# Attention, router and two expert layers in one launch: the first pair's values pooled part by part and sent through DRAM before the second half of the queries

### Which function is being tuned?

```python
# B, H, S, D = 8, 8, 576, 64; N = 4608 tokens, 512 wide; E = 8 experts, F = 1024
k_p = k.reshape(B, H, 72, 8, D).mean(axis=3)
v_p = v.reshape(B, H, 72, 8, D).mean(axis=3)
scores = scale * q @ k_p.T ; scores -= max
attn = exp(scores) / (sum(exp(scores)) + 1e-09)
x = (attn @ v_p), laid out as tokens x (heads * D)
# layer 1: two experts of eight for each token, by noisy logits
noisy = x @ w_gate + log1p(exp(x @ w_noise)) * noise
x = sum over the top 2 of weight * (relu(x @ w1[e]) @ w2[e])
# layer 2: one expert for each token, weighted by softmax and sigmoid gates
x = gate_w * sigmoid(x @ w_output_gate)[e] * (relu(x @ w1b[e]) @ w2b[e])
```

### What was edited?

VectorE reduces the first pair's values right behind its keys, and both part by part, each part through all three additions; TensorE transposes a part of the keys when it is reduced, with filler between. The round of the first values through DRAM is queued on SyncE ahead of the second half of the first queries, which also waits for the first half. The gates are loaded by SyncE behind the values and laid out by GpSimd (before: by ScalarE). The two batches' values are transposed in step -3 in two PSUM banks and gated in step -2 (before: both in step -1, one behind the other in one bank); `vpT` has two buffers. The tails of the first queries are loaded behind the second pair's keys. The noise is loaded behind the last pair's values (before: between the second pair's queries and its values). The filler ahead of the keys is 18 matmuls long, where it was 44.

```diff
...
-WARM_UP = 44
+WARM_UP = 18
...
-        vpT = put("vpT", [P, KC, SP])
+        vpT = put("vpT", [P, 2, KC, SP])
...
                 else:
-                    sp.wait_ge(v0_ready, 1)
+                    sp.wait_ge(v0_ready, CUT)
...
             parts_in(0, 0)
             parts_in(0, 1)
+            for g, o in ((w_gate, 0), (w_noise, E)):
+                sp.dma_start(gates[:, 0, :, o:o + E], g.rearrange("(c p) e -> p c e", p=P)).then_inc(gates_loaded, 16)
+            values_round(0)
+            sp.wait_ge(q0_loaded[0], 32)
             queries_in(sp, 0, JM // 2, JM, q0_loaded[1])
-            tails_in(0)
-            values_round(0)
             for g in range(1, G):
                 parts_in(g, 0)
+                if g == 1:
+                    tails_in(0)
                 if g >= 2:
                     sp.wait_ge(qt_done, J * (g - 1) + PRIMED)
                 queries_in(sp, g, 0, JM, q_loaded[g % 2])
                 tails_in(g)
-                if g == 1:
-                    sp.dma_start(nz[:].rearrange("p (g j) e -> p g (j e)", j=J),
-                                 noise.rearrange("(g p j) e -> p g (j e)", g=G, j=J)).then_inc(noise_loaded, 16)
                 parts_in(g, 1)
                 values_round(g)
+            sp.dma_start(nz[:].rearrange("p (g j) e -> p g (j e)", j=J),
+                         noise.rearrange("(g p j) e -> p g (j e)", g=G, j=J)).then_inc(noise_loaded, 16)
...
-            pool.wait_ge(v0_ready, 1)
+            pool.wait_ge(gates_loaded, 32)
+            for a, (top, end) in enumerate(sides):
+                pool.tensor_copy(gbd[top:end, :, a * 2 * E:(a + 1) * 2 * E], gates[top:end, 0, :, :]).then_inc(gbd_ready, 1)
+            pool.wait_ge(gbd_ready, 2)
+            pool.wait_ge(v0_ready, CUT)
...
-            def values_out(b):
+            def values_out(b, bank):
                 act.wait_ge(vt_done, b + 1 + PRIMED)
-                act.wait_ge(vw_done, b + PRIMED)
-                act.copy(vpT[:].rearrange("p c s -> p (c s)"), psX[:, 0, 0:KC * SP]).then_inc(vT_ready, 1)
-
-            def gated_out(b):
+                act.wait_ge(vw_done, max(b - 1, 0) + PRIMED)
+                act.copy(vpT[:, b % 2].rearrange("p c s -> p (c s)"), bank[:, 0:KC * SP]).then_inc(vT_ready, 1)
+
+            def gated_out(b, bank):
                 act.wait_ge(vw_done, b + 1 + PRIMED)
...
-            act.wait_ge(gates_loaded, 32)
-            act.wait_ge(consts_pool, CONSTS)
-            for a, (top, end) in enumerate(sides):
-                act.copy(gbd[top:end, :, a * 2 * E:(a + 1) * 2 * E], gates[top:end, 0, :, :]).then_inc(gbd_ready, 1)
...
-                if i == -1:
-                    for b in range(2):
-                        values_out(b)
-                        gated_out(b)
+                if i == -3:
+                    values_out(0, psX[:, 0])
+                    values_out(1, psO[:, 0])
+                if i == -2:
+                    gated_out(0, psX[:, 0])
+                    gated_out(1, psO[:, 0])
...
-            def tree(of, first_sum, second_sum):
-                for t in range(CUT):
-                    n = CUT * of + t
-                    dve.wait_ge(ring_loaded[n], 16)
-                    halves(sums[:, t * CUT:(t + 1) * CUT], ring[:, n], 4 * D, first_sum)
-                dve.wait_ge(first_sum, CUT)
-                halves(sums[:, :, 0:2 * D], sums, 2 * D, second_sum)
-                dve.wait_ge(second_sum, 1)
-
-            tree(0, k0_sum1, k0_sum2)
-            for c in range(2):
-                halves(kp[:, :, c * D:(c + 1) * D], sums, D, k0_ready)
-            dve.wait_ge(k0_ready, 2)
+            def tree(of, t, first_sum, second_sum):
+                n, part = CUT * of + t, slice(t * CUT, (t + 1) * CUT)
+                dve.wait_ge(ring_loaded[n], 16)
+                halves(sums[:, part], ring[:, n], 4 * D, first_sum)
+                dve.wait_ge(first_sum, t + 1)
+                halves(sums[:, part, 0:2 * D], sums[:, part], 2 * D, second_sum)
+                dve.wait_ge(second_sum, t + 1)
+                return sums[:, part]
+
+            for t in range(CUT):
+                a = tree(0, t, k0_sum1, k0_sum2)
+                dve.tensor_tensor(kp[:, t * CUT:(t + 1) * CUT].rearrange("p n (c d) -> p n c d", c=2),
+                                  a[:, :, 0:D].unsqueeze(2).broadcast_to([P, CUT, 2, D]),
+                                  a[:, :, D:2 * D].unsqueeze(2).broadcast_to([P, CUT, 2, D]), ALU.add).then_inc(k0_ready, 1)
+            dve.wait_ge(k0_ready, CUT)
+            for t in range(CUT):
+                halves(vpool[:, t * CUT:(t + 1) * CUT], tree(1, t, v0_sum1, v0_sum2), D, v0_ready)
...
-                if i == -3:
-                    tree(1, v0_sum1, v0_sum2)
-                    halves(vpool[:], sums, D, v0_ready)
...
-                    pe.wait_ge(k0_ready, 2)
+                    pe.wait_ge(k0_ready, t + 1)
...
-            def values(b):
+            def values(b, bank):
                 pe.wait_ge(kT_ready, CUT * (b // 2 + 1) + PRIMED)
-                pe.wait_ge(vw_ready, b + PRIMED)
+                if b >= 2:
+                    pe.wait_ge(vw_ready, b + PRIMED)
...
-            keep_warm(WARM_UP, psO[:, 0, :])
+            keep_warm(WARM_UP, psT[:, 0, :])
             pe.wait_ge(consts_pool, CONSTS)
             for t, bank in enumerate((psX[:, 0], psO[:, 0], psO[:, 1])):
                 keys(0, t, bank)
+                keep_warm((7, 7, 20)[t], psT[:, 0, :])
...
-                if i == -1:
-                    for b in range(2):
-                        values(b)
-                        gated(b)
+                if i == -3:
+                    values(0, psX[:, 0])
+                    values(1, psO[:, 0])
+                if i == -2:
+                    gated(0, psX[:, 0])
+                    gated(1, psO[:, 0])
...
-                    keep_warm(2, psO[:, 0, :])
-                    pe.wait_ge(pT_ready, i + 2 + PRIMED)
                     pair = (i + 1) // J
                     if (i + 1) % J == 0:
                         pe.wait_ge(vw_ready, 2 * pair + 2 + PRIMED)
+                    keep_warm(2, psO[:, 0, :])
+                    pe.wait_ge(pT_ready, i + 2 + PRIMED)
...
```

More of the change, by code:

```diff
@@ L574, in _ @@
                 act.sem_inc(s, 16)
-            def gates_in(m, done):
-                for g, o in (((w_gate, 0), (w_noise, E)), ((w_gate2, 0), (w_out2, E)))[m]:
-                    act.dma_start(gates[:, m, :, o:o + E], g.rearrange("(c p) e -> p c e", p=P)).then_inc(done, 16)
             queries_in(act, 0, 0, JM // 2, q0_loaded[0])
-            gates_in(0, gates_loaded)
             def keys_out(g, t, bank):
@@ L598, in gated_out @@
                     act.wait_ge(pv_done, J * (b // 2 - 1) + PRIMED)
-                act.copy(vp[:, b % 4, :, VW:OW], psX[0:SP, 0, KC * SP:KC * SP + H * 2 * E]
+                act.copy(vp[:, b % 4, :, VW:OW], bank[0:SP, KC * SP:KC * SP + H * 2 * E]
                          .rearrange("p (h e) -> p h e", e=2 * E)).then_inc(vw_ready, 1)
@@ L611, in _ @@
                 if later and step == 8:
-                    gated_out(2 * g + 3)
+                    gated_out(2 * g + 3, psX[:, 0])
                 if tile(i + 1):
@@ L628, in _ @@
                 if later and step == 6:
-                    values_out(2 * g + 2)
+                    values_out(2 * g + 2, psX[:, 0])
                 if later and step == 7:
-                    gated_out(2 * g + 2)
-                    values_out(2 * g + 3)
+                    gated_out(2 * g + 2, psX[:, 0])
+                    values_out(2 * g + 3, psX[:, 0])
                 if tile(i + 3):
@@ L645, in _ @@
                         act.dma_start(rows[:, m:m + 2, :], xa[:, n]).then_inc(x1_stored[n], 16)
-            gates_in(1, gates2_loaded)
+            for g, o in ((w_gate2, 0), (w_out2, E)):
+                act.dma_start(gates[:, 1, :, o:o + E], g.rearrange("(c p) e -> p c e", p=P)).then_inc(gates2_loaded, 16)
             def totals_out(m):
@@ L1056, in values, with gated @@
                     low, high = sides[hd % 2]
-                    t = pe.matmul(psX[low:high, 0, hd // 2 * SP:(hd // 2 + 1) * SP], vp[:, b % 4, hd, 0:D],
+                    t = pe.matmul(bank[low:high, hd // 2 * SP:(hd // 2 + 1) * SP], vp[:, b % 4, hd, 0:D],
                                   ident[0:SP, 0:SP], start=True, stop=True)
                 t.then_inc(vt_done, 1)
-            def gated(b):
+            def gated(b, bank):
                 pe.wait_ge(vT_ready, b + 1 + PRIMED)
@@ L1066, in gated @@
                     o = KC * SP + c * 4 * E
-                    t = pe.matmul(psX[0:SP, 0, o:o + 4 * E], vpT[:, c, :], gbd[:, c, :], start=True, stop=True)
+                    t = pe.matmul(bank[0:SP, o:o + 4 * E], vpT[:, b % 2, c, :], gbd[:, c, :], start=True, stop=True)
                 t.then_inc(vw_done, 1)
-            keep_warm(WARM_UP, psO[:, 0, :])
+            keep_warm(WARM_UP, psT[:, 0, :])
             pe.wait_ge(consts_pool, CONSTS)
```

(8 more changed lines are left out.)

### What does the profiler show before the change?

The page is one execution under the profiler, slowest core; times in us unless marked ns, Lnnn a source line. Parts: engine busy times, 40 slices in busy tenths (PEclk is TensorE's granted clock), DMA queues, the critical chain, the costliest instruction groups (busy, mean ns, idle before and its releaser), DMA issues.

```text
span 1910.5 us, 40519 instructions
## 1 busy us (share of the span) xinstructions
PE 1832.1 (96%) x11629; PEld 1494.1 (78%) x11630; DVE 543.4 (28%) x1178; ACT 495.1 (26%) x886; POOL 855.6 (45%) x842
## 2 busy tenths in 40 slices
PE   6999779999999999999999999988899999999997
PEld 4777558888888888888888888866788887788886
DVE  3566672222222222222222222202322222222221
ACT  2455342222222222222222222222222222222221
POOL 1547057263552733616337273151277638717210
PEclk8999889999999999999999999998799999999999
DMA  7886704243342432424325242154034323413100
GB/s 221 232 258 196 261 17 120 40 109 65 78 98 40 110 61 56 109 40 104 71 45 126 42 104 61 21 172 132 24 118 122 103 70 117 129 41 104 41 28 7
DMA packets 95436, 185.90 MB, mean 97 GB/s; under 512 B 22732, under 2 KB 24780, under 8 KB 95376
## 3 DMA queue, kind: packets, MB, share of 16 engines
q1 hardware_dynamic: 59760, 106.34, 18.7%
q0 software_dynamic: 24672, 58.75, 15.3%
q10 hardware_dynamic: 10944, 19.99, 3.1%
HBM read 138.23 MB, written 52.30 MB: 100 GB/s over the span
## 4 chain that ended last, share of the span: by engine, by line
PE 88%; DVE 3%; DMA 3%; issue 2%; SPq 1%; POOL 1%; ACT 1%; ACTq 0%; POOLq 0%; DVEq 0%
PE psQ L1199 12%; PE psQ L1201 12%; PE psS L1201 12%; PE psQ L1200 12%; PE psS L1200 12%; PE psS L1199 12%; PE psT L1228 5%; PE psX L1190 3%; PE psO L1140 2%; PE psT L1084 1%; DMA x2t<-x 1%; PE psS L1098 1%; PE psS L1169 1%; PE psT L1038 1%; PE psQ L1115 1%
## 5 line engine op out<-in xcount | busy, mean ns | idle before, releaser
L1199 PE MATMUL psQ<-W,hh 128*128 x976 | 394.0, 404 | 4.9 <-DVE hl L940 3.7
L1199 PE MATMUL psS<-W,xh 128*128 x976 | 392.0, 402 | 6.6 <-DVE xl L921 5.8
L1201 PE MATMUL psS<-W,xl 128*128 x976 | 384.0, 393 | 0.0
L1200 PE MATMUL psS<-W,xh 128*128 x976 | 383.2, 393 | 0.0
L1201 PE MATMUL psQ<-W,hl 128*128 x976 | 383.2, 393 | 0.0
L1200 PE MATMUL psQ<-W,hh 128*128 x976 | 381.5, 391 | 0.0
L523 POOL DMA_INDIRECT x<-y,scol x79 | 126.0, 1595 | 513.6 <-issue 260.6
L940 DVE TENSOR_TENSOR hl<-psT,hh 128x512 fp32r<-128x512 f32 x244 | 157.2, 686 | 631.7 <-ACT hh L702 631.7
L465 POOL TENSOR_TENSOR W<-raw,W 128x512 f32 x256 | 326.7, 1286 | 0.0
L688 ACT ACTIVATE y<-psQ,w_all 128x512 f32<-128x512 f32 x122 | 83.9, 688 | 619.6 <-PE psQ L1201 619.6
L1199 PEld LDWEIGHTS psS<-W,xh 128*128 128x128 f32 x976 | 184.6, 189 | 43.8 <-issue 8.1
(11 more groups left out here) (176 smaller groups left out, 1740.7 us busy)
## 6 DMA issues: line engine op xcount, KB each, us to landing
raw<-in_moe_w_dram SPq DMA_DIRECT2D x256, 256.0 KB, 2.6
ring<-in_k_dram SPq DMA_DIRECT2D x12, 768.0 KB, 7.4
ring<-in_v_dram SPq DMA_DIRECT2D x12, 768.0 KB, 11.4
x<-zeros SPq DMA_DIRECT2D x36, 256.0 KB, 2.9
x2t<-x ACTq DMA_DIRECT2D x18, 512.0 KB, 5.2
x<-xa ACTq DMA_DIRECT2D x16, 512.0 KB, 4.3
qb<-in_q_dram SPq DMA_DIRECT2D x6, 1024.0 KB, 18.7
xg<-x,gcol POOLq DMA_INDIRECT x122, 4.2
```

The source lines that it names most:

```text
L1199: pe.matmul(o, a, hi, start=(c == 0), stop=False)
L1200: pe.matmul(o, a, lo, start=False, stop=False)
L1201: last = pe.matmul(o, b_, hi, start=False, stop=(c == count - 1))
```

### How fast was the old version?

| | before |
|---|---|
| median time | 1902.51 us |
| the profiled execution: time | 1912.17 us |
| its span | 1910.5 us |
| mean granted TensorE clock | 0.975 |
| TensorE busy | 1832.1 us (96%) |
| TensorE busy in 0 to 21 us / 21 to 45 us | 12.74 / 17.19 us |
| granted clock in 0 to 21 / 21 to 45 / 45 to 81 / 81 to 215 us | 1.00 / 0.71 / 0.91 / 1.00 |
| first product with values (L1140) starts | 45.50 us |
| last product with values starts | 215.78 us |
| rate of the transfers in 0 to 21 us | 309 GB/s |

### What did the forecast say?

The first 80 us were taken as bound by loads and a chain of handovers, not arithmetic. First product 8.5 us earlier, 1 us lost at the second pair: 1902.5 - 7.5 = 1895.0 us, 8 times in 10 between 1891.0 and 1899.5.

### What happened to the run time?

The edit hardly moved the run time (-0.31%).

| | before | after |
|---|---|---|
| median time, 20 runs each | 1903.79 us (1900.26 to 1912.98) | 1899.49 us |
| ratio of the times | | 0.9969, 95% interval 0.9957 to 0.9982 |
| profiled execution: time / span | 1912.17 / 1910.5 us | 1898.09 / 1896.0 us |
| first product with values | 45.50 us | 35.47 us |
| second product | 52.72 us | 39.84 us |

The change makes the kernel faster: by the ratio 5.9 us (3.4 to 8.2), by the medians 4.3. The interval's slow end is a gain of 0.18%. One of the 20 runs after took 2616.48 us with a granted clock of 0.65 and is left out of the ratio, but not of the median of 1899.49, which is 1899.09 without it.

A forecast was written before the change was run, and what follows sets the result against it.

The forecast's parts named there:

- First link: Start of the kernel: values in at about 17 us, back at 24 to 25, first product at 37, 8.5 us earlier.
- Second link: SyncE's loads for the second pair start at about 25 us instead of 36; its values come at about 73, 7.7 earlier.
- Third link: TensorE at the second pair: its values come a little later than TensorE, which eats 1 us of the 8.5 us gain.
- way to a slower end: Tails and postponed queries delay the second pair's values to 83 us, TensorE's clock falls, end near 1907; slower given 0.04.
- The rest: After the second pair: steps of 4.4 to 4.7 us are TensorE's own, noise loads long before the router, gain reaches the end.

### Why was the prediction right in direction and size, and where it was not?

**The main cause.** The gain comes from VectorE's order: it sums the first pair's values as soon as they are loaded, instead of after the first scores. That alone, put into the kernel before, gave a ratio of 0.9964 (0.9949 to 0.9980), where the whole change gave 0.9969 (0.9957 to 0.9982). The change without it was slower than before, 1.0022 (1.0007 to 1.0038). The first values leave for DRAM at 20.5 us instead of 33.3, and the loads that stand behind them in SyncE's program start at 23.5 instead of 36.2.

**Forecast of 7.5 us, measured 5.9 (3.4 to 8.2).** Faster was forecast and came; 7.5 lies in the interval, and the traces show attention ending 7.0 us earlier. That the median after, 1899.49, lies within the range of 1891.0 to 1899.5 by 0.01 us is luck; the forecast was worked from a median before of 1902.51, which is 1903.79 in the 20 runs. Faster by over 0.2% was given 0.86: the measured gain is 0.31%, with an interval from 0.18%.

**First link, forecast: values in at 17 us, back at 24 to 25, first product at 37.** The loads ran slower than the forecast took them: 276 GB/s over the first 21 us, where it worked with 7.1 MB by 21.4 us, that is 332 GB/s. The kernel before ran at 307 GB/s up to there and had moved 6.6 MB, so the 7.1 was misread. The last part of the values was summed from 18.54 us and TensorE took them at 25.68. The way from there to the product was given 12 to 13 us and took 9.8, so that the product still started early, at 35.47. By the second product the lead was 12.9 us: in the kernel before that step ran at a granted clock of 0.57 (7.22 us), and in the changed kernel at full clock (4.37 us).

**Second link, forecast: the second pair's values at 73 us, 7.7 earlier.** They came at 70.91, 9.85 earlier. The forecast let SyncE's loads for it start at 25 us and TensorE take the values 13 us after the last of them had landed, which leaves 35 us for the loads. Measured: they started at 23.50, the last landed at 58.96, 35.5 us later, and TensorE took the values 11.95 us after that. So two terms were mis-sized, the start by 1.5 us and the way behind the landing by 1.1. GpSimd had one sum left there instead of two.

The length of the loads came out near, but not by the terms given for it. An earlier start by 11.2 us, 5.13 us for the noise and 7 us of added transfers make 71.4 and not 73. The 7 us are borne out: with the second half of the first queries and their tails put back ahead of the first store, the loads for the second pair took at most 28.0 us (29.24 to 57.2), 7.5 less. The issue times (8.56 us for the tails, 5.13 for the noise) are not what such a load costs: with the tails issued behind the values, these were issued 4.1 us earlier and landed no earlier (last sum at 59.64 against 59.03 us); with the noise put back, the issue of the values came 5.9 us later and their store 1.9 us later. The DMA engines were full from 25 to 59 us with the tails in either place (share 1.05), and I read the length of an issue there as the time until the queue accepts it; no run isolates this. The Trainium skill, "Perfetto Trace Analysis", section "DMA Instruction — HWDGE (DVE, Sync)", says that the profiler's window of such an instruction covers the generating of descriptors and not the movement of data. The trace agrees: the store of the first values had an issue of 0.34 us and landed after 2.08 us in the changed kernel, and an issue of 0.89 us and landed after 7.37 with SyncE's order put back.

**Third link, forecast: TensorE's wait for the second pair's values eats 1 us of the first gain, and that is all. This is the step that failed.** Of the lead of 11.5 us at the seventh product 6.7 were left at the ninth. TensorE idled 2.77 us for the second pair's values (before: 1.16), and 3.1 us more went to steps at the lower clock (granted 0.59 of full over 8 us). The forecast had the fall of the clock only in its way to a slower end, and put it at nothing in the sum; it happened although the values came early. That the sum still came near is luck, two errors against each other: more gained at the first link and on the second pair's values than forecast, and more given back between them.

**What I left open and should have asked: which part carries it.** The prediction credits the queue order and the noise along with VectorE's order. With SyncE's order at the start put back the first product came at 43.09 us, 7.6 later, since the store then took 7.37 us to land behind the queries; yet the ratio stayed 0.9969 (0.9953 to 0.9985). With the noise put back between the second pair's loads it was 0.9963 (0.9944 to 0.9982). My reading is that attention after the start is bounded by when the second pair's values return. With VectorE's new order they returned at nearly the same time in all kernels, read back from 65.4 to 69.1 us: TensorE took them at 70.9 to 72.5 us where it had to wait, and at 72.8 and 75.2 where it came later than they did. What TensorE alone wins ahead of that point is waited away there, with the lower clock on top, as the changed kernel shows: it led the kernel with VectorE's order alone by 6.15 us at the second product and was 1.2 us behind it at the ninth.

**The rest held.** From the ninth product on the steps are the same to 0.1 us but for a few; the lead of 6.7 at the ninth product is 7.0 at the last, 6.7 at the first expert matmul and 7.1 at the gating stretch. The noise, loaded from 151 us, did not hold up the router, as the lead of 6.7 at the first expert matmul shows.

**What stays open.** Differences of 1 to 4 us between the variants show in their traces at the last product (208.2 to 212.5 us) but not in the times, whose intervals are 6 to 7 us wide for 12 runs; the variants with the later last products are not slower as timed. One trace of each does not say whether such a difference repeats: the changed kernel and the one with the tails behind the values are the same program up to the second pair's loads, and their first products started at 35.47 and 38.23 us. The other parts of the change (18 filler matmuls for 44, the transposes two steps earlier, the gates laid out by GpSimd, the postponed second half of the queries) were not put into the kernel before one by one. Together and without VectorE's order they made it 4.2 us slower; which of them costs is open.

### What carries over to other kernels?

Find the resource whose result starts the next series of loads, and move that first: here it was two lines in VectorE's program, and the queue reordered around it added nothing in the time that these runs resolve. Before counting a lead as gain, look for the next point where the engine meets somebody else's data; a lead that arrives there early turns into a wait, and on TensorE into slow steps behind the wait. Do not move a consumer to an earlier step than its data can come: the same transposes that waited 0.25 us with early values waited 12.04 us with late ones.

### What did the runs show of the hardware?

- A small store landed later behind earlier transfers of its queue: 288 KB after 2.08 us where nothing was ahead of it, and after 7.37 us behind 1.05 MB of queries and 0.26 MB of tails.
- Issue times on a full queue do not add up to when the last transfer lands: the values' issue took 6.93 us in the changed kernel, 4.73 with the tails behind it and 4.89 with the noise before it, and the last part of the values was summed from 59.03, 59.64 and 60.92 us.
- Idle of 1.16 us before the second pair's values left the granted clock at 1.00 (67 to 82 us, kernel before), and 2.77 us was followed by 0.59 over 8 us (changed kernel). After 4.14 us (noise put back) two steps took 10.29 us, the wait included, and 9.23 us, where the kernel before took 6.37 and 6.09. But 1.81 us before the first pair's values, with the tails behind the second pair's values, was followed by transposes of 1.19 and 1.23 us, where they took 0.72 in the changed kernel: the length of a single gap does not tell.
- A stretch that no variant touches, the gating between the expert layers, took from 62.2 to 69.3 us in seven executions, as much as the whole effect under study.
